# A second copy of the row buffer in a fused attention and two-stage expert kernel

## What was changed

`xrow` gets a second copy, and half g uses copy g modulo 2. `rows_out` of half g waits for the scatters of half g-2, not of half g-1, and for none in halves 0 and 1. Everything that reads or writes `xrow` is told which copy. The small tables that VectorE works out after half 7 (`t_a`, `t_b` and four vectors) have no tiles of their own any more, but lie in the attention's score buffers `att_h` and `att_l`, which are no longer in use then.

```diff
--- before.py
+++ after.py
@@ -134,7 +134,7 @@
         gf = act_buf[:, 0:4 * HALF].rearrange("p (s n) -> p s n", s=4)
         gh = act_buf[:, 4 * HALF:6 * HALF].bitcast(F16).rearrange("p (s n) -> p s n", s=4)
         gl = act_buf[:, 6 * HALF:8 * HALF].bitcast(F16).rearrange("p (s n) -> p s n", s=4)
-        xrow = sb("xrow", [128, NC, ROWW], F32)
+        xrow = sb("xrow", [128, 2, NC, ROWW], F32)
         top = sb("top", [128, NC, 8], F32)
         topi = sb("topi", [128, NC, 8], U32)
         topf = sb("topf", [128, NC], F32)
@@ -186,12 +186,11 @@
         t_gap = sb("t_gap", [128, NE], F32)
         t_first = sb("t_first", [128, 1], F32)
         slot_no = sb("slot_no", [128, REST], F32)
-        t_a = sb("t_a", [128, REST, NE], F32)
-        t_b = sb("t_b", [128, REST, NE], F32)
-        t_row = sb("t_row", [128, REST], F32)
-        t_last = sb("t_last", [128, REST], F32)
-        t_exp = sb("t_exp", [128, REST], F32)
-        t_x = sb("t_x", [128, REST], F32)
+        late_tab = lambda tile: tile[:, :, :].rearrange("p h t -> p (h t)").bitcast(F32)[:, 0:REST * NE
+                                                                                         ].rearrange("p (s e) -> p s e", e=NE)
+        t_a, t_b = late_tab(att_h), late_tab(att_l)
+        t_row, t_last, t_exp, t_x = [att_h[:, :, :].rearrange("p h t -> p (h t)").bitcast(F32)[:, i:i + REST]
+                                     for i in range(REST * NE, REST * (NE + 4), REST)]
         seen = sb("seen", [128, TABLE], F32)
         pick_third = sb("pick_third", [128, 1], F32)
         third_sel = sb("third_sel", [128, NE], F32)
@@ -228,8 +227,8 @@
         w_count = lambda m: 16 * (m // 2 + 1 - (m % 2 == 0 and m > 2))
 
 
-        late_cols = xrow[:, :, :].rearrange("p s n -> p (s n)")[:, 1024:1024 + 8 * NE]
-        gcol = xrow[:, :, :].rearrange("p s n -> p (s n)")
+        late_cols = xrow[:, 0, :, :].rearrange("p s n -> p (s n)")[:, 1024:1024 + 8 * NE]
+        gcol = xrow[:, 0, :, :].rearrange("p s n -> p (s n)")
         wide = [wide_stage[:, 0, :], wide_stage[:, 1, :], act_buf[:, :], wide_more[:, :], w1_sb[0].bitcast(F32)]
         first_w_in = lambda i, part: part[:, :, i * (FF // 2):(i + 1) * (FF // 2)]
         heads = lambda tile: tile[:, :].rearrange("p (h t) -> p h t", h=H // 2)
@@ -598,7 +597,7 @@
                     pool.sem_inc(pool_went, 1)
                 pool.indirect_dma_start(out=rows[:, :],
                                         out_offset=bass.IndirectOffsetOnAxis(ap=pos[:, j:j + 1], axis=0),
-                                        in_=xrow[:, j, :], in_offset=None).then_inc(scattered, 16)
+                                        in_=xrow[:, g % 2, j, :], in_offset=None).then_inc(scattered, 16)
 
             def unit_low(n):
 
@@ -760,9 +759,10 @@
             def rows_out(g):
 
                 act.wait_ge(mm2_done, UP + NF * (g + 1))
-                act.wait_ge(scattered, UPD + 16 * NC * g)
+                if g > 1:
+                    act.wait_ge(scattered, UPD + 16 * NC * (g - 1))
                 for j in range(NC):
-                    act.activation(xrow[:, j, 0:NW], b_o[j][:, 0:NW], ACT.Copy, scale=Y2OUT
+                    act.activation(xrow[:, g % 2, j, 0:NW], b_o[j][:, 0:NW], ACT.Copy, scale=Y2OUT
                                    ).then_inc(row_done, 1)
 
             def exps(g):
@@ -1176,27 +1176,27 @@
 
 
             K = 7
-            lg = xrow[:, :, DM:DM + NE]
+            lg = lambda g: xrow[:, g % 2, :, DM:DM + NE]
 
             def gate_top(g):
                 dve.wait_ge(row_done, UP + NC * (g + 1))
                 dve.sem_inc(dve_went, 1)
                 for j in range(NC):
-                    last = dve.max(top[:, j, :], lg[:, j, :])
+                    last = dve.max(top[:, j, :], lg(g)[:, j, :])
                 last.then_inc(gate_chain, 1)
 
             def gate_index(g):
                 dve.wait_ge(gate_chain, K * g + 1)
-                dve.tensor_tensor(ex[:, :, :], lg, top[:, :, 0:1].to_broadcast([128, NC, NE]), ALU.subtract
+                dve.tensor_tensor(ex[:, :, :], lg(g), top[:, :, 0:1].to_broadcast([128, NC, NE]), ALU.subtract
                                   ).then_inc(ex_in, 1)
                 for j in range(NC):
-                    last = dve.max_index(topi[:, j, :], top[:, j, :], lg[:, j, :])
+                    last = dve.max_index(topi[:, j, :], top[:, j, :], lg(g)[:, j, :])
                 last.then_inc(gate_chain, 1)
 
             def gate_number(g):
                 dve.wait_ge(gate_chain, K * g + 2)
                 dve.tensor_copy(topf[:, :], topi[:, :, 0]).then_inc(gate_chain, 1)
-                dve.tensor_copy(xrow[:, :, TOKC], token_no[:, :])
+                dve.tensor_copy(xrow[:, g % 2, :, TOKC], token_no[:, :])
 
             def gate_onehot(g):
                 dve.wait_ge(gate_chain, K * g + 3)
@@ -1216,7 +1216,7 @@
 
             def gate_weight(g):
                 dve.wait_ge(gate_chain, K * g + 6)
-                dve.reciprocal(xrow[:, :, GATE], exe[:, :]).then_inc(gate_chain, 1)
+                dve.reciprocal(xrow[:, g % 2, :, GATE], exe[:, :]).then_inc(gate_chain, 1)
 
             def place_rows(g):
```

## The computation

```python
# attention, B=4, H=8, S=768, D=48
for t in range(S):
    cur = np.einsum('bhd,bhe->bhde', u[None] * kt, vt)
    y[:, :, t] = np.einsum('bhd,bhde->bhe', rt, state + cur)
    state = wt[:, :, :, None] * state + np.einsum('bhd,bhe->bhde', kt, vt)
# feed-forward, 384 -> 2048 -> 384
h = x @ w_in
g = np.maximum(h, 0.0) + alpha * np.minimum(h, 0.0)
x = g @ w_out
# experts, 8 of 384 -> 1024 -> 384
logits = x @ w_gate
expert_idx = np.argmax(logits, axis=1)
for e in range(E):
    mask = expert_idx == e
    h = np.maximum(x[mask] @ w1[e], 0.0)
    out[mask] = gate_w[mask, None] * (h @ w2[e])
```

## Where the time went without the edit

| | |
|---|---|
| device time, median of 3 | 773.97 us (772.36 to 774.94) |
| the profiled execution: time, span | 773.2 us, 771.5 us |
| TensorE busy (PE) | 731.8 us, 95% of the span |
| VectorE (DVE), GpSimd (POOL), ScalarE (ACT) busy | 470.6, 393.3, 365.3 us |
| TensorE's share of the chain that ended last | 63% |
| DMA's share of that chain | 8%, of which 2% is `route_rows<-xrow,pos`, the scatter |

### Its profile

How to read it: one execution, slowest core, us unless ns; L and a number is a source line. 1 busy time by engine, 2 the same in 40 slices (tenths; PEclk the granted TensorE clock), 3 DMA queues, 4 the chain that set the end, 5 groups by cost and what they waited for, 6 DMA issues and landing times.

```text
span 771.5 us, 17776 instructions
## 1 busy us (share of the span) xinstructions
PE 731.8 (95%) x6779; PEld 514.2 (67%) x6779; DVE 470.6 (61%) x970; ACT 365.3 (47%) x735; POOL 393.3 (51%) x379
## 2 busy tenths in 40 slices
PE   5899999999998999999999999998999999999996
PEld 3476655656655666665666666556788878878874
DVE  8898858778667777777787764645333323323321
ACT  3654566666656656647757665553122212212210
POOL 7454497778768759768777876252101111111111
PEclk9989999999999999999999999999999999999998
DMA  9928455465374663654644247994699776776773
GB/s 342 393 90 231 166 190 194 138 229 187 102 257 188 212 218 121 235 179 161 221 141 173 84 163 243 342 358 156 227 391 401 281 256 209 242 264 210 241 259 120
DMA packets 42695, 170.05 MB, mean 220 GB/s; under 512 B 5198, under 2 KB 13136, under 8 KB 37104
## 3 DMA queue, kind: packets, MB, share of 16 engines
q1 hardware_dynamic: 30160, 108.18, 39.5%
q10 hardware_dynamic: 8928, 50.51, 18.5%
q0 software_dynamic: 3520, 10.17, 3.4%
HBM read 132.30 MB, written 37.33 MB: 220 GB/s over the span
## 4 chain that ended last, share of the span: by engine, by line
PE 63%; POOL 9%; DMA 8%; DVE 6%; issue 6%; ACT 3%; SPq 1%; POOLq 0%; ACTq 0%; DVEq 0%
PE bank L1752 5%; PE bank L1754 5%; PE bank L1753 5%; PE bank L1743 5%; PE bank L1740 5%; PE bank L1741 5%; PE bank L1895 5%; PE bank L1897 5%; PE bank L1896 5%; PE bank L1861 4%; PE bank L1862 4%; PE bank L1863 4%; DMA arena<-w_exp_dram 3%; POOL act_buf L613 3%; DMA route_rows<-xrow,pos 2%
## 5 line engine op out<-in xcount | busy, mean ns | idle before, releaser
L613 POOL TENSOR_TENSOR act_buf<-act_buf 128x384 f16<-128x384 f32 x128 | 120.4, 940 | 138.9 <-ACT act_buf L809 137.8
L1306 DVE SCALAR_TENSOR_TENSOR act_buf<-neg,slope,bank 128x384 f32<-128x384 f32 x128 | 77.7, 607 | 91.6 <-ACT neg L802 90.9
L699 POOL DMA_INDIRECT out_dram<-neg,dest x28 | 27.6, 985 | 202.0 <-DVE neg L1569 202.0
L1752 PE MATMUL bank<-arena,act_buf 128*128 128x392 f16 x384 | 127.1, 331 | 2.4 <-ACT xrow L765 2.2
L1754 PE MATMUL bank<-arena,act_buf 128*128 128x392 f16 x384 | 126.9, 331 | 0.0
L1753 PE MATMUL bank<-arena,act_buf 128*128 128x392 f16 x384 | 126.9, 330 | 0.0
L1740 PE MATMUL bank<-xh,arena 128*128 128x384 f16 x384 | 125.1, 326 | 1.4 <-DVE arena L1038 0.8
L1741 PE MATMUL bank<-xl,arena 128*128 128x384 f16 x384 | 124.9, 326 | 0.0
L1861 PE MATMUL bank<-shared,arena 128*128 128x128 f16 x672 | 114.1, 219 | 2.2 <-DVE shared L1495 1.7
L1862 PE MATMUL bank<-shared,arena 128*128 128x128 f16 x672 | 114.1, 219 | 0.0
L1863 PE MATMUL bank<-shared,arena 128*128 128x128 f16 x672 | 114.1, 219 | 0.0
(11 more groups left out here) (187 smaller groups left out, 1555.3 us busy)
## 6 DMA issues: line engine op xcount, KB each, us to landing
arena<-expert_split ACTq DMA_DIRECT2D x28, 1536.0 KB, 7.7
arena<-w_exp_dram SPq DMA_DIRECT2D x32, 768.0 KB, 6.3
expert_split<-arena SPq DMA_DIRECT2D x32, 768.0 KB, 4.4
arena<-expert_split SPq DMA_DIRECT2D x9, 1536.0 KB, 9.3
arena<-rk_in_dram SPq DMA_DIRECT2D x24, 512.0 KB, 6.4
arena<-rk_tok_dram SPq DMA_DIRECT2D x24, 384.0 KB, 3.7
arena<-w_dram SPq DMA_DIRECT2D x24, 256.0 KB, 6.4
shared<-route_rows ACTq DMA_DIRECT2D x31, 197.0 KB, 2.5
```

Source lines behind the costliest of these rows:

```text
L613: pool.tensor_tensor(gl[:, f % 4, :], gf[:, f % 4, :], gh[:, f % 4, :], ALU.subtract).then_inc(gl_done, 1)
L1752: pe.matmul(at, gh[:, f % 4, ts], woh[:, f, :], start=(f == 0), stop=False)
```

## Timing with the edit

Change in run time: +0.78%.

The changed kernel is slower: 780.09 us, median of 15 executions (776.34 to 784.84), against 774.94 us for the kernel before in 15 executions alongside (772.36 to 777.04). The ratio is 1.0078, 95% interval 1.0061 to 1.0095: slower, and by under 1%. (The ratios of this document are estimates with an interval, not quotients of two medians, and lie within 0.2% of those; the quotient here is 1.0066.) The profiled execution took 780.53 us with a span of 778.8 us.

What follows compares the result with a forecast made beforehand. TensorE was taken as the bound; its missing 2.17, 0.32 and 0.62 us at three boundaries gave 3.1 us at most, less some 0.5 us for remaining waits: 2.6 us gained, 771.4 us forecast, range 769.6 to 773.8 us.

Steps and rivals of the forecast that it cites:

- a gain of 2.6 us: Whole kernel: at most 3.1 us missing on TensorE at three boundaries, less some 0.5 us for waits that stay.
- ScalarE's copies of finished rows waited for the scatters of the half before: Five of seven boundaries between halves: ScalarE idles 10.7 us, at most 4.1 us at once; most of it costs nothing.
- TensorE waited 2.2 us for the copies: TensorE waits for the row copies only twice, 2.2 us in all, 1.6 us of it at 243 us.
- Moving the late tables: After half 7: tables only move to buffers that the attention has left; no instruction added.
- ScalarE's stall at the row copies: The 4.07 us stall also delays activations behind the copies; TensorE waits another 0.56 us at 247 us.
- "the same": Copies, scatters and gate work stay as before; the change adds no instruction.
- the transfers of the experts' weights: Halves start earlier but meet these transfers: gain lost, overlap with scatters costs another 1 us, 775 us; slower had chance 0.06.

## Review

### Why the prediction was wrong

The prediction was a gain of 2.6 us; the kernel lost 5.15 us at the median (780.09 against 774.94 us); the estimated ratio is 1.0078 (1.0061 to 1.0095).

**What was right.** ScalarE's copies of finished rows waited for the scatters of the half before, 10.7 us in all, and TensorE waited 2.2 us for the copies. A second row buffer takes both waits away, and did. Moving the late tables showed no cost beyond the noise: alone it measured a ratio of 1.0012, interval 0.9994 to 1.0031.

**The step that failed.** The forecast took ScalarE's stall at the row copies (4.07 us at the longest) as a pure delay, with the copies, the scatters and the gate work "the same", so that taking it away could only move things forward. In fact the stall did something useful. It cut off GpSimd's input, and the pause in GpSimd's work let a waiting VectorE instruction through. That instruction, the low part of v, has both inputs in SBUF. It needs 0.55 us alone. At the boundaries near 240 and 364 us it comes up while a certain operation of GpSimd runs (the low part of a weight unit), and from there on it didn't get through until GpSimd paused: it ended 0.43 us after the row of back-to-back operations. Before, GpSimd ran dry there after three operations, and the instruction took 3.3 us. With the stall gone GpSimd had input for three more, and it took 6.83 us. The scores of the next half come right behind it on VectorE, so TensorE waited 3.6 us for them at each of the two boundaries, and ran at a lowered clock behind each wait.

**The main cause, shown.** At two boundaries VectorE's instruction was held for 6.83 us by GpSimd's unbroken work, and TensorE was idle 3.6 us for it each time:

- With only the old wait put back, the kernel took 774.27 us (ratio 1.0002), and the instruction 3.24 us.
- With one wait added to GpSimd ahead of its second tile, which makes the gap, the changed kernel took 768.61 us (0.9946), and the instruction 1.17 us.
- With that wait put later and later, the instruction took 3.23, 4.08, 5.23 and, without it, 6.83 us, and the ratio rose from 0.9970 and 0.9972, which can't be told apart, to 1.0054 and 1.0078. Three of the lengths (1.2, 4.1, 5.2 us) had been worked out from GpSimd's timeline before the runs; the 3.23 us had been expected at 2.2 us at most. In two of these kernels one of the two boundaries was short (1.00 us), where VectorE came one GpSimd operation later.
- With its second input read from PSUM in place of SBUF, the instruction took 0.55 us in the midst of GpSimd's work, with no wait added (0.9935, with that subtraction left out).

The page "SBUF — State Buffer" of the Trainium skill, section "Who interferes with whom", states that "a DVE instruction with two SBUF inputs contends with a GpSimd instruction that reads SBUF"; its section "SBUF: two separate sides" adds that whichever of the two starts first has the shared ports for its whole instruction, while the other is blocked. The first statement agrees with these runs (3.3 to 6.83 us against 0.55 us). The second agrees with most instances: 14 of 18 in the changed kernel ended 0.4 us after the one GpSimd operation that had begun before them, with the next one following at once. It falls short at the two that matter: there VectorE was held not for one operation but for six in a row (239.21 to 246.54 us), five of which began after it. What decides whether it is one operation or a row is open. In all runs together, each of the 16 instances that came up during GpSimd's unit operation, with another operation right behind it, was held until GpSimd paused.

**The size.** In the profiled execution TensorE was idle 3.6 us at each of the two boundaries. Behind each idle time its granted clock was below full: 0.73 and 0.84 in two stretches of 4 us, and 0.57 in one. That is at most 4 x (0.27 + 0.16) = 1.7 us, and 4 x 0.43 = 1.7 us (less, as far as the low clock and the idle time coincide). Together 2 x (3.6 + 1.7) = 10.6 us, against 2.17 + 0.32 us idle there before, so 8.1 us more; some 0.6 us of idle time near 485 us went away. The starts of the same instruction in the two profiles bear this out: the changed kernel is 1.1 us behind at 239 us, before the first of the two boundaries, 4.2 us behind at 264 us, 3.9 us at 363 us, 8.6 us at 387 us and 7.7 us at 449 us. The boundaries thus cost 3.1 and 4.7 us, 7.8 us together, some of which is made up again behind them. The spans differ by 7.3 us (778.8 less 771.5).

The medians differ by 5.15 us, and why less isn't settled. In both profiles of the changed kernel both boundaries were long, but its times spread over 8.5 us. With the latest of the added waits one of the two was short, because VectorE came one GpSimd operation later; the same in some executions of the changed kernel would explain it, but no profile shows it there.

**What the forecast could have seen.** The profile before had the row: the same instruction took 0.84 us at most chunks, about 2.4 us at three boundaries, and 3.27 and 3.30 us at the two near 240 and 364 us, the first exactly where the longest stall was to be removed. Its group mean (1.3 us, 24 instructions) hid it. The forecast also named a way to become slower, the transfers of the experts' weights; it was the wrong one.

**What the second buffer is worth.** With the instruction let through in both kernels, the one with a single row buffer took 0.9993 of before (0.9970 to 1.0017), the one with two took 0.9946 and, repeated, 0.9938. The difference is about 0.5% or 4 us; the intervals, each 0.25 to 0.3% wide to either side, don't tell it from the 2.6 us of the forecast. With both changes TensorE was not idle at all in the stretches round the two boundaries (8 of 8 us busy at each). The predicted mechanism was real, but needed a second change.

### What to carry to other kernels

A wait between two engines may also pace a third. Before taking one away, look at what all engines do during it, and above all at instructions that are much longer there than elsewhere: those are held, and the stall may be what ends it. Where VectorE has operations with two inputs in SBUF on a path that matters, look at how long they take beside unbroken work of GpSimd. Here one wait of GpSimd for that very operation made a pause of 0.5 us at each of the two long boundaries, and turned a loss of 0.8% into a gain of 0.5%.

### What the runs showed of the hardware that was not expected

- A VectorE instruction with two SBUF inputs was held through a whole row of back-to-back GpSimd operations, six of them, and ended 0.43 us after the last (also 0.43 us in the kernel before, after three). Its length was then set by when GpSimd paused. In the kernels with an added wait the pause at these boundaries lasted only 0.50 or 0.51 us, and it was VectorE's own instruction that ended it.
- The same instruction mostly got in between two GpSimd operations that follow at once (14 of 18 times in the changed kernel, 0.82 to 1.32 us), and then delayed the second (1.58 in place of 1.27 us, 1.97 in place of 1.65 us). It was held through a row each of the 16 times, over all runs, that it came up during the unit operation with another operation behind it. The reason is not known.
- VectorE's operations with one input in SBUF and one in PSUM did not stretch: those of line 1306 took 0.58 to 0.62 us from 62 to 470 us, in both kernels, beside the same GpSimd work.
- TensorE's clock fell behind idle times of 3.6 and 2.0 us (0.57 to 0.93 in stretches of 4 us), and stayed at 1.00 behind those of 0.9 us, and of 1.6 us near 243 us in the kernel before. The matmuls of 392 columns behind a 3.6 us wait start 0.33 us apart (250.12, 250.44, 250.77 us) in place of 0.17 us (243.35, 243.52, 243.69 us in the kernel before), half the speed: this is the level of 1.2 GHz. A stall thus costs more than its length: up to 1.7 us on top of 3.6 us here. The matmul that ends the wait in the changed kernel, and the next:

```profile
249.51 0.81 PE L1672 MATMUL bank<-ident,shared 128*128 128x128 f32 x4 [3.60 <-DVE att_l L1133]
250.12 0.53 PE L1752 MATMUL bank<-arena,act_buf 128*128 128x392 f16 x1
```
